# First sort of a two-layer mixture of experts: gate product in four column groups, sort chain on VectorE alone

### Which function is being tuned?

```python
for t in range(S):                      # f, i from f_logit and lower_bound
    h = f[:, t] * h + i[:, t] * x[:, t]
    y[:, t] = h
...
def _moe_ref(x, expert_emb, tau, w1, w2):          # N, D, E, F = 10112, 256, 8, 1024
    logits = xn @ en.T / tau                       # rows divided by their norms
    expert_idx = np.argmax(logits, axis=1)
    probs = np.exp(logits - logits.max(-1, keepdims=True))
    probs /= probs.sum(-1, keepdims=True) + 1e-09
    gate_w = probs[np.arange(N), expert_idx]
    for e in range(E):
        h = np.maximum(x[mask] @ w1[e], 0.0)       # mask: expert_idx == e
        out[mask] = gate_w[mask, None] * (h @ w2[e])
...
def _moe2_ref(x, w_gate, w1, w2):
    logits = x @ w_gate                            # the rest as above
```

### Which lines change?

TensorE multiplies four units at a time, each in its own 32 columns of the array, into one bank of 128 partitions. ScalarE copies each transposed unit over the unit's own weights in SBUF, with no separate buffer; all 16 units have SBUF of their own, and the last two loads now stand ahead of the first tile's weights. All units come ahead of the table's products, and the gates are transposed back behind the second chunk. The splits of the first tile's weights move on ScalarE to between the chunks. TensorE computes the sums ahead of the cumulative counts, and these have a semaphore of their own. VectorE takes both operations on the logits and a memset from GpSimd, whose iotas move to the start; and eight operations on the slots (`b2`, `bv`) become two.

```diff
@@ -129,9 +129,8 @@
 
 
         gate_only = ExitStack()
-        w2_stage = [sb(f"w2_stage{n}", [P, 2, WE // 2], fp32, gate_only) for n in range(5)]
-        w2_turn = sb("w2_turn", [P, 2 * DC * 512], fp32, gate_only)
-        sb("behind_turn", [P, P], fp32, gate_only)
+        w2_stage = [sb(f"w2_stage{n}", [P, 2, WE // 2], fp32, gate_only) for n in range(6)]
+        sb("behind_stage", [P, P], fp32, gate_only)
         held = sb("held", [P, HELD_TILES, ROW], fp32, gate_only)
         gate_only.close()
         w1h, w1l, w2h, w2l = [], [], [], []
@@ -232,14 +231,24 @@
         w2_units = [w1raw[:, 1, h * WE // 2:(h + 1) * WE // 2] for h in range(2)]
         w2_units += [w2raw[:, 1, h * WE // 2:(h + 1) * WE // 2] for h in range(2)]
         w2_units += [t[:, h, :] for t in w2_stage for h in range(2)]
-        USED = len(w2_units)
-        w2_units += w2_units[4:4 + WUNITS - USED]
-        gate_T = w2_stage[2][0:GM, 0, :]
+        assert len(w2_units) == WUNITS
+        gate_T = w2_stage[0][:, 0, 0:512]
         gates = shifted[:, :, :].rearrange("p t e -> p (t e)")[:, 0:E * EW].rearrange("p (e x) -> p e x", x=EW)
         T_BANK, TAB_BANK = [5, 7], 4
         zrow = yb[0:TT, 0, 0:D + 2]
-        W_BANK = [6, S_BANK]
-        assert USED == 14 and GM <= P and FH * P == 512 and 8 * GM <= 512
+        W_BANK = 6
+        GC, GN = 4, WUNITS // 4
+        GCOL = P // GC
+        assert GN * E == GCOL and FH * P == 512 and GN == 4 and E == 2 * GC
+
+        def unit_of(u):
+
+            n, g = divmod(u, GC)
+            return n % 2, 2 * g + n // 2
+
+        def turned_w2(u, c):
+
+            return w2_units[u].rearrange("p (n d) -> p n d", d=D)[:, :, c * P:(c + 1) * P]
 
         const_in = sem("const_in")
         pool_c = sem("pool_c")
@@ -563,6 +573,8 @@
                 link(v.tensor_tensor(oh[:, 0:T, :], key[:, 0:T, :],
                                      over_e(row(FIRST_R)), ALU.is_equal))
                 mark["oh"] = count[0]
+                link(v.memset(where[:, :, T:T + 1], -1.0))
+                link(v.tensor_tensor(shifted[:, 0:T, :], logit[:, 0:T, :], over_e(row(MAX_R)), ALU.subtract))
 
                 dve.wait_ge(pe_s, 2)
                 for b in range(2):
@@ -581,7 +593,8 @@
                 dve.wait_ge(pool_s, 2)
                 link(v.tensor_scalar(row(NORM_R), norm[:, :], 1e-6, None, ALU.add))
                 link(v.reciprocal(norm_e[:, :], row(NORM_R)))
-                mark["norm"] = count[0]
+                v.tensor_tensor(shifted[:, 0:T, :], shifted[:, 0:T, :], over_e(norm_e[:, :]),
+                                ALU.mult).then_inc(shift_ok, 2)
                 for _ in unit_list(PM):
                     pass
                 dve.wait_ge(act_s, 2)
@@ -594,22 +607,19 @@
                 link(v.tensor_copy(pair[:, 0:T, 1], tok_a[:, :]))
                 mark["pair"] = count[0]
 
+                dve.wait_ge(cum_ok, 1)
                 for b in range(2):
                     link(v.tensor_tensor(run_ap(before2, b, T), run_ap(before, b, T),
                                          bank[b][:, 0:EH * T], ALU.add))
-                for e in range(E):
-
-                    v.scalar_tensor_tensor(bv[:, e, :], b2[:, e, :], e8[:, 6, e:e + 1], oh[:, 0:T, e],
-                                           ALU.add, ALU.mult).then_inc(dve_c, 1)
-                count[0] += E
-                dve.wait_ge(dve_c, count[0])
+                link(v.tensor_tensor(b2, b2, e8[:, 6, :].unsqueeze(2).to_broadcast([P, E, T]), ALU.add))
+                link(v.tensor_tensor(bv, b2, oh[:, 0:T, :].rearrange("p t e -> p e t"), ALU.mult))
                 link(v.tensor_reduce(row(SLOT_R), bv.rearrange("p e t -> p t e"), AX.X, ALU.add))
                 link(v.tensor_copy(ints[:, 0, 0:T], row(SLOT_R)))
                 link(v.tensor_scalar(ints[:, 1, 0:T], ints[:, 0, 0:T], 7, None, ALU.arith_shift_right))
                 link(v.tensor_scalar(ints[:, 2, 0:T], ints[:, 0, 0:T], P - 1, None, ALU.bitwise_and))
                 link(v.tensor_copy(where[:, :, 0:T], ints[:, 1:3, 0:T]))
 
-                dve.wait_ge(rep_ok, 3)
+                dve.wait_ge(rep_ok, 2)
                 for q, t0 in enumerate(range(0, T, RC)):
                     one_hots(q, t0, min(RC, T - t0), ST, tile_rep)
 
@@ -1033,9 +1043,7 @@
 
             def load_unit(u):
 
-                h, e = divmod(u, E)
-                if u >= USED:
-                    sp.wait_ge(w2_turned, (4 + u - USED + 1) * DC)
+                h, e = unit_of(u)
                 sp.dma_start(w2_units[u].rearrange("p (c d) -> p c d", c=FH),
                              w2a[e:e + 1, h * (F // 2):(h + 1) * (F // 2), :].rearrange("o (c p) d -> p (o c) d", p=P)
                              ).then_inc(all_in[u], 16)
@@ -1074,12 +1082,10 @@
                 if i.var is None and i.const == NCH - 1:
                     for n, k in enumerate(HELD):
                         store_held(n, k)
-                    for u in range(8, USED):
+                    for u in range(8, WUNITS):
                         load_unit(u)
                     load_w1(Index(0))
                     load_w2(Index(0))
-                    for u in range(USED, WUNITS):
-                        load_unit(u)
 
             run_steps(sp, 0, NCH, a_step, LOOP_K - 1, 5)
 
@@ -1105,7 +1111,7 @@
             sp.dma_start(rows_av[:, :, D:D + 2], pair[:, 0:TT, :]).then_inc(pair_out, 16)
             sp.wait_ge(dve_c, mark["experts"])
             read_expert(Index(1))
-            sp.wait_ge(w2_turned, 4 * DC)
+            sp.wait_ge(gate_ok, 1)
             load_w1(Index(1))
             load_w2(Index(1))
             read_expert(Index(2))
@@ -1187,6 +1193,10 @@
 
             pool.wait_ge(dve_c, mark["f"])
 
+            for table, count_t in ((lane_rep, P), (tile_rep0, WA)):
+                pool.iota(table[:, :, :], pattern=[[1, count_t], [0, 2]], base=0, channel_multiplier=0,
+                          allow_small_or_imprecise_dtypes=True).then_inc(rep_ok, 1)
+
             def a_half(k, c, nt):
                 w = nt * P
                 wait(pool, tanh_ok, k.value(2, c + 1))
@@ -1207,27 +1217,6 @@
 
             run_steps(pool, 0, NCH, a_step, LOOP_K, 2)
 
-            def number_tables():
-                for table, count_t in ((lane_rep, P), (tile_rep0, WA)):
-                    pool.iota(table[:, :, :], pattern=[[1, count_t], [0, 2]], base=0,
-                              channel_multiplier=0,
-                              allow_small_or_imprecise_dtypes=True).then_inc(rep_ok, 1)
-
-                pool.memset(where[:, :, TT:TT + 1], -1.0).then_inc(rep_ok, 1)
-
-            def shift_logits():
-
-                pool.wait_ge(dve_c, mark["max"])
-                largest = small[:, MAX_R, 0:TT].unsqueeze(2).to_broadcast([P, TT, E])
-                pool.tensor_tensor(shifted[:, 0:TT, :], logit[:, 0:TT, :], largest,
-                                   ALU.subtract).then_inc(shift_ok, 1)
-
-                pool.wait_ge(dve_c, mark["norm"])
-                pool.wait_ge(shift_ok, 1)
-                pool.tensor_tensor(shifted[:, 0:TT, :], shifted[:, 0:TT, :],
-                                   norm_e[:, :].unsqueeze(2).to_broadcast([P, TT, E]),
-                                   ALU.mult).then_inc(shift_ok, 1)
-
             def resort(r):
 
                 lo, hi = part_of(r)[0:2]
@@ -1240,10 +1229,6 @@
 
             norms(0, NCH - 2)
             norms(NCH - 2, NCH).then_inc(pool_s, 1)
-            pool.wait_ge(h_ok, 2 * NCH)
-            pool.wait_ge(back_ok, 2 * NCH)
-            number_tables()
-            shift_logits()
             for s in range(2):
                 pool.wait_ge(h_out[s], H_STORES)
             pool.wait_ge(held_out, HELD_STORES)
@@ -1361,25 +1346,24 @@
 
             def keep_turned(u):
 
-                wait(act, gate_ok, u - 1)
                 for c in range(DC):
                     act.wait_ge(w2_turned, 2 * u + c + 1)
-                    o = (2 * (u % 2) + c) * 512
-                    nc.scalar.activation(w2_turn[:, o:o + 512], bank[T_BANK[c]][:, :],
+                    nc.scalar.activation(turned_w2(u, c), bank[T_BANK[c]][:, :].rearrange("p (n x) -> p n x", x=P),
                                          ACT.Copy).then_inc(w2t_ok, 1)
 
-            def keep_sums(h):
-
-                act.wait_ge(gate_ok, E * (h + 1))
-                nc.scalar.activation(gate_T[:, h * 512:(h + 1) * 512], bank[W_BANK[h]][0:GM, :],
-                                     ACT.Copy).then_inc(gateT_ok, 1)
+            def keep_sums():
+
+                act.wait_ge(gate_ok, GN)
+                nc.scalar.activation(gate_T, bank[W_BANK][:, :], ACT.Copy).then_inc(gateT_ok, 1)
 
             def keep_gates():
 
                 act.wait_ge(gate_done, 1)
-                nc.scalar.activation(gates.rearrange("p e (f k) -> p f e k", k=E),
-                                     bank[T_BANK[0]][:, 0:FC * GM].rearrange("p (f e k) -> p f e k", e=E, k=E),
```

(101 more changed lines are left out.)

### What did one profiled run look like?

One profiled execution on the slowest core, in us unless ns is written; L12 is line 12 of the kernel. 1 busy time (PEld: TensorE's weight loads), 2 busy tenths in 40 slices (PEclk: granted clock), 3 DMA queues, 4 the chain that ended last, 5 costly groups with the idle time before them and its releaser, 6 DMA issues.

```text
span 1218.4 us, 27873 instructions
## 1 busy us (share of the span) xinstructions
PE 1183.6 (97%) x9799; PEld 1145.0 (94%) x9799; DVE 965.1 (79%) x1568; ACT 815.9 (67%) x1476; POOL 417.3 (34%) x421
## 2 busy tenths in 40 slices
PE   6998989999999999999999999999999999999997
PEld 6984579999999999999999999999999999999996
DVE  5997768888777777789877789987777777788885
ACT  5994567878666666666666656566666666677874
POOL 5554123223211212122312153443435444345431
PEclk9999999999999999999999999999999999999999
DMA  8999968888767676779777676556666666678780
GB/s 299 364 331 374 128 205 269 269 272 281 232 216 237 209 241 220 225 177 255 208 230 227 209 204 231 194 196 217 217 217 220 225 228 217 211 248 290 256 271 17
DMA packets 194898, 284.35 MB, mean 233 GB/s; under 512 B 39478, under 2 KB 155026, under 8 KB 194802
## 3 DMA queue, kind: packets, MB, share of 16 engines
q1 hardware_dynamic: 182418, 250.00, 65.3%
q0 software_dynamic: 12384, 33.10, 7.8%
HBM read 250.48 MB, written 33.49 MB: 233 GB/s over the span
## 4 chain that ended last, share of the span: by engine, by line
PE 86%; DVE 8%; issue 3%; ACT 2%; DMA 1%; POOL 0%; SPq 0%; DVEq 0%; ACTq 0%; POOLq 0%
PE back L1783 38%; PE bank L1762 33%; PE bank L1754 3%; PE bank L1731 3%; PE back L1598 2%; PE bank L1574 2%; PE bank L1756 1%; DVE w2l L511 1%; DVE w1l L503 1%; PE bank L1642 1%; DVE hl L920 1%; DVE gx L527 1%; ACT w1h L1342 1%; PE back L1666 1%; PE bank L1666 0%
## 5 line engine op out<-in xcount | busy, mean ns | idle before, releaser
L1762 PE MATMUL bank<-xs,w1h 128*128 128x256 f32 x2496 | 463.1, 284 | 2.4 <-DVE h_sum L913 1.6
L1783 PE MATMUL back<-w2h,hh 128*128 128x264 f32 (+1 forms) x1376 | 392.8, 285 | 0.4 <-DVE hl L920 0.4
L1783 PE MATMUL back<-w2l,hh 128*128 128x264 f32 (+1 forms) x1376 | 389.8, 283 | 0.0
L1783 PE MATMUL back<-w2h,hl 128*128 128x264 f32 (+1 forms) x1376 | 388.6, 282 | 0.0
L1762 PEld LDWEIGHTS bank<-xs,w1h 128*128 128x128 f32 x2496 | 381.8, 188 | 5.3 <-issue 1.5
L1495 ACT ACTIVATE hh<-bank 128x512 fp32r<-128x512 f32 x312 | 186.5, 598 | 277.1 <-PE bank L1762 275.1
L1762 PE MATMUL bank<-xs,w1l 128*128 128x256 f32 x1248 | 348.9, 280 | 0.0
L920 DVE SCALAR_TENSOR_TENSOR hl<-bank,hh 128x512 fp32r<-128x512 f32 x312 | 215.3, 690 | 113.8 <-ACT hh L1495 111.4
L503 DVE TENSOR_TENSOR w1l<-w1raw,w1h 128x1024 fp32r<-128x1024 f32 x188 | 230.3, 1225 | 46.0 <-ACT w1h L1342 45.1
L1783 PEld LDWEIGHTS back<-w2h,hh 128*128 128x128 f32 x1376 | 259.5, 189 | 0.6 <-DVE hl L920 0.6
L1783 PEld LDWEIGHTS back<-w2l,hh 128*128 128x128 f32 x1376 | 259.8, 189 | 0.0
(11 more groups left out here) (221 smaller groups left out, 1177.9 us busy)
## 6 DMA issues: line engine op xcount, KB each, us to landing
w1raw<-in_moe_w SPq DMA_DIRECT2D x94, 1024.0 KB
w2raw<-in_moe_w SPq DMA_DIRECT2D x94, 1024.0 KB, 5.6
rows_b<-yb SPq DMA_DIRECT2D x86, 128.0 KB, 2.5
xin<-in_x SPq DMA_DIRECT2D x19, 512.0 KB, 5.5
fin<-in_f_logit SPq DMA_DIRECT2D x19, 512.0 KB, 6.8
rows_a<-h_rows SPq DMA_DIRECT2D x12, 516.0 KB, 4.5
w_stage<-in_moe_w SPq DMA_DIRECT2D x12, 512.0 KB, 7.6
rows_a<-held SPq DMA_DIRECT2D x7, 516.0 KB, 6.7
```

Source lines behind the costliest of these rows:

```text
L1762: ins = mm(bank[j % UB][:, f * GW:(f + 1) * GW], w[p][:, o:o + P], xs[:, p, a, c * GW:(c + 1) * GW], start=k == 0, stop=k == 3 * DC - 1)
L1783: ins = mm(bank[Y_BANK + rows_slot(i, t)][:, 0:n], a[:, j, o:o + P], w[p][:, 2 * j + f, 0:n], start=(j, f, k) == (0, 0, 0), stop=(j, f, k) ...
```

### How fast was the old version?

| | us |
|---|---|
| median of 3 runs | 1220.01 (1219.12 to 1220.73) |
| profiled execution | 1220.1 |
| its span | 1218.4 |
| PE, DVE, ACT, POOL busy | 1183.6, 965.1, 815.9, 417.3 |
| scan's last step on DVE begins | 89.14 |
| one-hot of the expert (L563) begins | 96.98 |
| counts' first scan on DVE (L571) begins | 100.40 |
| first slot one-hots on DVE (L736) begin | 123.51 |
| DVE done with the one-hots, begins L720 | 138.33 |
| table read (L620) begins | 143.49 |
| first tile's first product (L1754) begins | 154.36 |

### What happened to the run time?

About level: a run takes 0.24% more time than it did.

The changed kernel took 1223.45 us (median of 20 runs, 1221.17 to 1224.41), the kernel before 1219.97 us (20 runs, 1218.99 to 1223.99). The ratio is 1.0024, 95% interval 1.0018 to 1.0030. It is slower, by about 3 us; the profiled execution has a span of 1222.0 us at a mean granted clock of 0.983, against 0.995 before.

The account below looks back on a forecast made before the run. It took a serial chain from the last scan to the first product as the bound, with TensorE bounding behind it; 8.5 us gained less 0.7 us given back made some 8 us, so 1212.3 us, between 1208.5 and 1217.5 us.

Parts of the forecast that it names:

- What the chain gains should reach the end almost whole: Behind the first layer's first product TensorE bounds the kernel, so the sort's gain was to reach the end nearly undiminished.
- Small operations stand still behind GpSimd, 3.0 us: VectorE's sort: three waits beside GpSimd, a copy of 8 elements and two shifts, removed for 3.0 us together.
- sums first, 1.1: VectorE's sort: computing the sums ahead of the cumulative counts was to save 1.1 us more.
- the multiplication gives back 0.8: VectorE's sort: the multiplication by the inverse norm, now on the chain, was to cost 0.8 us.
- VectorE's chain is what bounds the sort: Last scan to first product: a serial chain bounds, VectorE's sort first, then table products, gather and first tile.
- Four column groups side by side: TensorE's gate products: 32 products were to fall from 30 us to about 8 to 12.
- The rival that I named: Column groups run one after the other: 30 us ahead of the table, ending about 149, kernel about 1224 us; slower had 0.06.
- All units are done by about 125 us: TensorE's gate products in the sort: all finished by about 125 us, when the last units have landed.
- The table ends at about 138 us: End of the sort: VectorE's one-hots and ScalarE's share of them end the table at about 138 us, against 143.4.
- The gather moves by 5.5 us: Behind the table: the gather was to come 5.5 us earlier.
- The first product, with nothing before it, by about 8 us: First tile: without the 3.58 us of units after the gather, its first product was to come about 8 us earlier.
- The iotas at the start cost 0.7 us: Kernel start: the two iotas beside VectorE's set-up chain were to give back about 0.7 us.

### Why was the prediction wrong?

The forecast was 1212.3 us, 8 us faster; measured was 1223.45 us, about 3 us slower. The main cause of the slowdown is outside the sort: two small number tables, allocated ahead of the row buffers, moved these by 640 bytes a partition, and the layers lost 4.3 us. With only these tables placed elsewhere, the whole change took 1219.52 us (ratio to before 0.9986); with 640 unused bytes and nothing else, the kernel before took 1225.38 us (against 1221.19). Only the up products slow down, and they stream the buffer xs; that it is xs and not yb, which moved with it, is argued from that. The second cause is that of the 8 us expected in the sort, some 1 to 2 us arrived: 0.7 us by the two traces, 1.7 us (0.6 to 2.8) by the time of the change with its tables placed elsewhere.

- "What the chain gains should reach the end almost whole." This step failed and decided the sign. The code of the layers was the same, so I took their time as given. From the stage behind the sort to the last down products the lead of 0.70 us became a lag of 3.62 us, in up product groups of 1.42 us in place of 1.40. A line of the diff that only moves an allocation was not costed at all. With 640 unused bytes between the row buffers xb and xs, the kernel before took 1225.18 us in place of 1221.31, with 512 bytes 1221.36.
- "Small operations stand still behind GpSimd, 3.0 us; sums first, 1.1; the multiplication gives back 0.8; one-hots 3.5 us earlier." Right: the copy of 8 elements went from 1.19 to 0.17 us, and the one-hots began 3.4 us earlier after the start of the sort (26.51 against 29.93).
- That VectorE's chain is what bounds the sort. Wrong. With VectorE's and GpSimd's part of the change alone, and the number tables made in an early gap, the one-hots came 3.45 us earlier and the first chunk of the table's products 0.3 us; ScalarE stood in its order at the first tile's weights, idle for 4.58 us, and came to the one-hots over 5 us late (some 1.6 us of it for half clock on TensorE, which ran two steps between the splits in 4.63 us and not in 2.99). That kernel took 1220.56 us, against 1221.08.
- "Four column groups side by side, products from 30 us to 8 to 12." The mechanism was right and even better than that: eight products in 1.85 us, 7.5 us in all. The rival that I named, groups one after the other, is not what happened, though the time it gave, about 1224 us, is close to the measured one: that is chance.
- "All units are done by about 125 us." It was 128.7, and more to the point all of them stood ahead of the table in TensorE's order. TensorE's transpositions and ScalarE's copies, 0.6 us for each half of a unit, wait for each other and go at 1.4 us a unit, and at 100 to 106 us, where the granted clock was 0.53, three units took 5.55 us. The first chunk started 34.41 us into the sort, against 34.58 before (and 32.1 to 33.0 in traces of five kernels that differ from it by unused bytes alone and had full clock there): 7.9 us behind the first one-hots, so VectorE's gain turned into a wait for TensorE.
- "The table ends at about 138 us." Its last product ended at 143.9 us, hardly other than before (143.4). While the four weight splits lasted a chunk took 1.70 us on ScalarE (0.86 and 1.05 us less their overlap), where I had let it catch up. Then TensorE at half clock (1.2 GHz), 1.1 us a chunk, came in 1.9 us behind ScalarE's last share, where it was 1.0 us before. With the clock kept at 2.4 GHz in this stretch by unused products, the kernel took 1219.08 us in place of 1219.52; but these products stood in the table's way, so what the half clock costs isn't separated.
- "The gather moves by 5.5 us." After the start of the sort it was issued 0.1 us earlier and then took 6.40 us, not 4.28. It lands when 2 MB of the second unit's weights are through, and these are issued when VectorE knows the experts: 8.3 us from issue to landing in both kernels (141.13 to 149.4, 143.71 to 152.05). VectorE, held up at the chunks, came to the experts 2.6 us later (1.9 after the start of the sort). With the experts found ahead of the one-hots and the tables placed elsewhere, the rows came 3.45 us after the gather and the kernel took 1217.47 us, 2.05 us less than with the tables alone.
- "The first product, with nothing before it, by about 8 us." It came 1.2 us earlier after the start of the sort. That the units no longer stand behind the gather (4.45 us of TensorE) gave 3.2 us (from the first tile's rows to its first product there are 1.6 us in place of 4.8), but these rows themselves came 2.0 us later, for the gather's sake. The sum had a slip too: its own terms, 5.5 us of the gather and 3.58 us of units, make 9.1 us, not 8 or 8.5.
- "The iotas at the start cost 0.7 us." The row is right, 1.17 us in place of 0.40. In the kernel's time it isn't separated from noise: VectorE's and GpSimd's part alone took 1221.00 us with them (ratio 1.0002) and 1220.56 us with the iotas in an early gap (0.9990).

Most of the gain was there to be had: with the last four units beside the chunks, the splits behind them, the experts found half way and the row buffers in their old place, the kernel took 1214.73 us, 0.9941 of before, some 7 us. With the experts found first it was 1217.47 us without the new order. So the parts that the change made faster were of more use once the order of ScalarE and TensorE let them be.

### What carries over to other kernels?

Before you take off a chain what its rows cost, look at each engine's program order for what it will meet next: work taken out of a chain and put ahead of it on another engine left the end here where it was. Ask of every transfer what was issued just before it: here VectorE came later to the experts, and the weight loads that wait for them moved into the gather's way. And when a diff adds or moves an allocation, compare the time of untouched code per group of instructions, before and after; if it changes, put the buffer back where it was as the first experiment. Last, a stage whose start moves by 2 us between traces of one and the same sort needs more than one trace, and the kernel's time over several runs, before a difference of 1 us is explained.

### What did the runs show of the hardware that I had not expected?

- The place of the row buffers in SBUF, most likely that of the streamed operand xs, counts for fp32r products of 128x128 by 256. With xs moved, and other buffers with it, by 128 or 640 bytes a partition the kernel was slower by 0.3 to 0.4%, by 512 bytes not at all (1.0000, 0.9991 to 1.0010), by 992 bytes by 0.7%. Groups of 12 products took 1.42 us with 128 or 640 bytes, 1.40 with 512 and 1.43 with 992. What the rule is below 512 bytes, and which other access it collides with, is open.
- Four column groups, 128 rows by 32 columns each, run fully side by side in fp32: 16 instructions of 512 columns in 1.85 us, as long as four of them with 64 columns each took one after the other (1.86 us).
- Less work, and the clock fell. With its products four times as dense TensorE was busy for 16.2 of the 27 us from 134 to 161 us, where it had been for 24.5, and the granted clock there was 0.58 in place of 1.00. Unused products in this stretch kept it at 1.00. It isn't free: one gate product between two chunks took 2.78 us in one trace and 1.92 us in another of the same code, with a granted clock of 0.63 and 0.95, and the table was read 1.5 us later.
- With the experts found ahead of the one-hots, the issue of a load of 1 MB held SyncE's queue for 9.76 us, where such an issue takes 0.4 us later on. It stands behind the pair store, 79 KB that take 18.1 us to land before the change and 21.4 us after it; that the store is the cause wasn't tried. Issued 6 us later, with the experts found half way through the one-hots, the same load held the queue for 2.08 us.
